# Attention, dense layer and routed experts in one kernel: where the expert weights are split, and 96 turns of the identity

**Trace summary.** The page is one execution under the profiler, slowest core; times in us unless marked ns, Lnnn a source line. Parts: engine busy times, 40 slices in busy tenths (PEclk is TensorE's granted clock), DMA queues, the critical chain, the costliest instruction groups (busy, mean ns, idle before and its releaser), DMA issues.

```text
span 1192.8 us, 17668 instructions
## 1 busy us (share of the span) xinstructions
PE 1122.8 (94%) x5480; PEld 940.1 (79%) x5481; DVE 646.7 (54%) x1025; ACT 607.4 (51%) x991; POOL 511.1 (43%) x374
## 2 busy tenths in 40 slices
PE   4999999999999999999999999993999969999997
PEld 3666666666799999999999999993788857988786
DVE  6888888888355546454645542324441584242441
ACT  5888888887444435544444424322451534242451
POOL 6444555453445324453444422231642476014642
PEclk9999999999999999999999999997899989999999
DMA  2243222223233323325233434512653577125611
GB/s 71 62 125 85 57 58 58 58 58 106 91 107 122 112 80 107 106 82 177 79 106 106 152 133 171 189 56 74 225 188 115 186 275 248 52 92 199 237 40 53
DMA packets 118695, 140.14 MB, mean 117 GB/s; under 512 B 30739, under 2 KB 90643, under 8 KB 118656
## 3 DMA queue, kind: packets, MB, share of 16 engines
q1 hardware_dynamic: 113264, 120.81, 31.3%
q0 software_dynamic: 2800, 11.71, 2.6%
q10 hardware_dynamic: 2592, 7.12, 1.8%
HBM read 124.74 MB, written 16.17 MB: 118 GB/s over the span
## 4 chain that ended last, share of the span: by engine, by line
PE 78%; POOL 8%; DVE 5%; issue 3%; ACT 2%; ACTq 1%; DMA 1%; SPq 0%; POOLq 0%; DVEq 0%
PE banks L1217 12%; POOL w_lo L619 7%; PE banks L1313 7%; PE banks L1320 7%; PE banks L1317 7%; PE banks L1254 7%; PE banks L1256 7%; PE banks L1255 7%; PE banks L1378 5%; PE banks L1179 3%; PE banks L1202 3%; PE banks L1203 3%; ACT w_hi L831 2%; PE banks L1365 2%; PE banks L1367 2%
## 5 line engine op out<-in xcount | busy, mean ns | idle before, releaser
L551 POOL TENSOR_TENSOR wout_lo<-w_raw,wout_hi 128x768 fp32r<-128x768 f32 x64 | 119.2, 1863 | 269.1 <-ACT wout_hi L722 262.9
L619 POOL TENSOR_TENSOR w_lo<-w_raw,w_hi 128x768 fp32r<-128x768 f32 x64 | 135.8, 2155 | 118.0 <-ACT w_hi L835 115.7
L1217 PE MATMUL banks<-prob,v_ones 112*128 112x448 f32 x384 | 167.9, 541 | 0.7 <-ACT even_raw L669 0.7
L938 DVE TENSOR_TENSOR g_raw<-g_raw 128x448 f32<-128x448 f32 x64 | 53.7, 839 | 167.9 <-ACT g_raw L732 167.9
L1313 PE MATMUL banks<-g_hi,wout_lo 128*128 128x448 f32 x384 | 144.0, 375 | 0.0
L1254 PE MATMUL banks<-xhi,win_lo 128*128 128x448 f32 (+1 forms) x384 | 141.0, 367 | 1.1 <-DVE logits L981 1.1
L1317 PE MATMUL banks<-g_lo,wout_hi 128*128 128x448 f32 x384 | 141.9, 369 | 0.0
L1320 PE MATMUL banks<-g_hi,wout_hi 128*128 128x448 f32 x384 | 141.8, 369 | 0.0
L1255 PE MATMUL banks<-xlo,win_hi 128*128 128x448 f32 (+1 forms) x384 | 140.4, 366 | 0.0
L1256 PE MATMUL banks<-xhi,win_hi 128*128 128x448 f32 (+1 forms) x384 | 140.3, 365 | 0.0
L510 POOL TENSOR_TENSOR rrms<-msq,neg_half 112x8 f32<-112x8 f32 x48 | 78.6, 1638 | 127.4 <-DVE msq L872 127.2
(11 more groups left out here) (169 smaller groups left out, 2312.7 us busy)
## 6 DMA issues: line engine op xcount, KB each, us to landing
w_raw<-in_moe_w_in_dram SPq DMA_DIRECT2D x64, 384.0 KB, 4.0
w_raw<-in_moe_w_out_dram SPq DMA_DIRECT2D x64, 384.0 KB, 4.5
w_raw<-in_moe_w_dram SPq DMA_DIRECT2D x48, 512.0 KB, 5.9
w_raw<-in_moe_w_dram SPq DMA_DIRECT2D x64, 384.0 KB, 4.5
xrow<-sorted_rows ACTq DMA_DIRECT2D x18, 386.0 KB, 3.1
qk_raw<-in_q_dram SPq DMA_DIRECT2D x48, 112.0 KB, 2.3
qk_raw<-in_k_dram SPq DMA_DIRECT2D x48, 112.0 KB, 2.2
v_ones<-in_v_dram SPq DMA_DIRECT2D x48, 112.0 KB, 2.5
```

Source lines behind the costliest of these rows:

```text
L551: pool.tensor_tensor(wout_lo[c % 2][:], w_raw[c % RAW][:, 1], wout_hi[c % 2][:].bitcast(F32), ALU.subtract).then_inc(w_out_low, 1)
L619: pool.tensor_tensor(w2_lo[c][:], w2_raw[c][:], w2_hi[c][:].bitcast(F32), ALU.subtract).then_inc(w2_low, 1)
L1217: mm = pe.matmul(weigh, v_ones[r][:, t], prob[m % 3][:, t], start=(t == 0), stop=(t == TB - 1))
```

**Old kernel.**

- median of three runs: 1196.67 us (1195.88 to 1197.43)
- profiled execution: 1194.48 us, span 1192.8 us
- TensorE busy with products: 1122.8 us (94%)
- VectorE, ScalarE, GpSimd busy: 646.7, 607.4, 511.1 us
- chain that ended last: TensorE 78%, GpSimd 8% (7% of it L619), VectorE 5%, issue 3%, ScalarE 2%
- last product of the dense layer: starts at 805.36 us
- VectorE idle before it copies the dense sums out (L1031, at 805.86 us): 4.93 us
- granted TensorE clock from 820 to 830, and from 830 to 840 us: 0.55 and 0.50 of full
- TensorE's waits from 804 us on: for the row load 13.6 us; for L619 on GpSimd 10.2 in 21 waits; for L840 on ScalarE 9.2 in 7; for L1138 on VectorE 7.5 in 4; for L1148 on VectorE 4.7 in 1

**Computes.**

```python
def reference(**kwargs):
    attn_out = _attn_ref(...)            # RMS-normed q and k, softmax(q k') v; 4 x 12 heads, 448 x 64
    x = attn_out.transpose(0, 2, 1, 3).reshape(1792, 768)
    x = relu(x @ w_in) ** 2 @ w_out      # 768 -> 2048 -> 768
    logits = x @ w_gate                  # 8 experts, the best one for each row
    e_idx = np.argmax(logits, axis=1)
    gate_w = softmax(logits)[rows, e_idx]
    eom = sigmoid(x @ w_output_gate)
    for e in range(8):
        mask = e_idx == e
        out[mask] = gate_w[mask, None] * eom[mask, e, None] * (relu(x[mask] @ w1[e]) @ w2[e])
    return out                           # w1[e]: 768 x 1024, w2[e]: 1024 x 768
```

**Change tried.** Each weight piece's high and low part is made in the order in which TensorE uses it. GpSimd makes the low parts of seven of the eight w2 pieces and of one of the twelve half pieces of w1, VectorE the others. For the first expert, w2 is loaded ahead of w1, and both are split during the last dense batch and just behind it. The loop over the tiles of the first expert is written apart. In a tile ScalarE takes the first relu before it scales the result of the tile before, and asks for the next rows one step earlier. TensorE takes three blocks of half B, not two, before it turns half A's hidden values, and turns the identity 96 times between the last batch's rows and the first sorted rows.

```diff
@@ sync
-                    if last and 1 <= c <= KD:
-                        load_w1(0, c - 1)
-                    elif last and KD < c <= KD + C2:
-                        load_w2(0, c - 1 - KD)
+                    if last and 1 <= c <= C2 // 2:
+                        load_w2(0, 2 * c - 2)
+                        load_w2(0, 2 * c - 1)
+                    elif last and C2 // 2 < c <= C2 // 2 + KD:
+                        load_w1(0, c - 1 - C2 // 2)
...
@@ gpsimd
+            def low_w1(e):
+                half, k = POOL_PIECE          # (0, KD - 1)
...
+                pool.tensor_tensor(w1_lo[k][:, cols], w1_raw[k][:, cols], w1_hi[k][:, cols].bitcast(F32),
+                                   ALU.subtract).then_inc(w1_low_pool, len(DVE_PIECES))
...
             def dense_batch(b, post, more):
                 for c in range(C1):
+                    if not more and W2_AT < c <= W2_AT + HALF_C:      # W2_AT = 3
+                        low_w2(0, c - W2_AT - 1)
...
+            pool.wait_ge(up_done, C1 * B)
+            for c in range(HALF_C, POOL_C):                           # POOL_C = C2 - 1
+                low_w2(0, c)
+            low_w1(0)
             wait_rows(B - 1)
             store_rows()
...
-            with pool.Fori(0, E) as e:
+            _, end = tiles_of(pool, 0)
+            with pool.Fori(0, end) as n:
+                store_tile(n)
+            with pool.Fori(1, E) as e:
                 first, end = tiles_of(pool, e)
-                pool.wait_ge(tile_done, first + 1)
-                for c in range(C2):
...
-                    pool.tensor_tensor(w2_lo[c][:], w2_raw[c][:], w2_hi[c][:].bitcast(F32), ALU.subtract).then_inc(w2_low, 1)
+                low_w1(e)
+                for c in range(POOL_C):
+                    low_w2(e, c)
@@ scalar
+            def first_expert(b, c):
+                if W2_AT <= c < W2_AT + HALF_C:
+                    high_w2(0, c - W2_AT)
+                if c >= W1_AT:                                        # W1_AT = C1 - 3
+                    act.wait_ge(w_in_low, C1 * b + c + 1)
+                    act.wait_ge(w_out_low, C1 * b + c + 1)
+                    for k in ((0, 1, 2), (3,), (4, 5))[c - W1_AT]:
+                        high_w1(0, 0, k)
+                        high_w1(0, 1, k)
...
+            def tile(n):
+                act.wait_ge(up_a_done, n + 2)
+                act.activation(h[:, 0:HALF_F], banks[:, UP_A, 0:HALF_F], ACT.Relu).then_inc(h_a_set, 1)
+                scale_half(n)
...
+                read_turned_rows(n + 1)
+                load_rows(n + 2)
+                act.wait_ge(h_b_turned, n + 1)
...
-                for half_done, at in ((up_a_done, 0), (up_b_done, HALF_F)):
-                    act.wait_ge(half_done, first + 1)
-                    for k in range(KD):
...
+                act.wait_ge(up_a_done, first + 1)
+                for k in range(KD):
+                    high_w1(e, 0, k)
+                act.wait_ge(up_b_done, first + 1)
+                high_w1(e, 1, 0)
+                high_w1(e, 1, 1)
                 act.wait_ge(tile_done, first + 1)
-                for c in range(HALF_C):
...
+                high_w2(e, 0)
+                high_w1(e, 1, 2)
+                high_w1(e, 1, 3)
+                high_w2(e, 1)
+                high_w1(e, 1, 4)
+                high_w1(e, 1, 5)
+                high_w2(e, 2)
+                high_w2(e, 3)
@@ vector
+                    if not more and W2_AT + 2 <= c < W2_AT + 2 + HALF_C:
+                        high_w2(0, HALF_C + c - W2_AT - 2)
...
+                else:
+                    dve.wait_ge(up_done, C1 * B)
+                    for half in range(2):
+                        for k in range(KD // 2):
+                            low_w1(0, half, k)
+                    low_w2(0)                                         # the last w2 piece
...
             dense_batch(B - 1, True, False)                           # ends with the copy of the sums
+            for half in range(2):
+                for k in range(KD // 2, KD):
+                    if (half, k) != POOL_PIECE:
+                        low_w1(0, half, k)
             read_logits(B - 1)
...
+                for k in range(KD - 1):
+                    low_w1(e, 0, k)
+                low_w1(e, 1, 0)
+                low_w1(e, 1, 1)
                 dve.wait_ge(tile_done, first + 1)
+                high_w2(e, 4)
+                low_w1(e, 1, 2)
+                low_w1(e, 1, 3)
+                high_w2(e, 5)
+                low_w1(e, 1, 4)
+                low_w1(e, 1, 5)
+                high_w2(e, 6)
+                high_w2(e, 7)
+                low_w2(e)
@@ tensor
+            with pe.Fori(0, 12) as _:
+                for _ in range(8):
+                    pe.transpose(banks[:, 7, 0:P], ident[:], ident[:])
             turn_rows(0)
...
-                    up_block(e, 0, 1)
-                    up_block(e, 1, 1)
+                for k in range(KD // 2):
+                    up_block(e, k, 1)
```

More of the change, by code:

```diff
@@ L138, in attention_moe_kernel @@
         w1_high = sem("w1_high")
-        w1_low = sem("w1_low")
+        w1_low_dve = sem("w1_low_dve")
+        w1_low_pool = sem("w1_low_pool")
         w2_high_act = sem("w2_high_act")
         w2_high_dve = sem("w2_high_dve")
-        w2_low = sem("w2_low")
+        w2_low_pool = sem("w2_low_pool")
+        w2_low_dve = sem("w2_low_dve")
         row_loaded = sem("row_loaded")
@@ L291, in attention_moe_kernel @@
         at[0] = x_tail
-        w2_lo = [lsb(f"w2_lo{c}", [P, DM], F32R) for c in range(6)]
+        w2_lo = {c: lsb(f"w2_lo{c}", [P, DM], F32R) for c in (0, 1, 4, 5, 6, 7)}
         assert at[0] <= layer_base - PAIRS * S * 4
         at[0] = xlo_tail
-        w2_lo += [lsb(f"w2_lo{c}", [P, DM], F32R) for c in range(6, C2)]
+        for c in (2, 3):
+            w2_lo[c] = lsb(f"w2_lo{c}", [P, DM], F32R)
+        assert at[0] <= layer_base - PAIRS * S * 4 + (B - 1) * KD * S * 4
         h = lsb("h", [P, F2])
@@ L314, in attention_moe_kernel @@
         RANK_BANK = 6
+        W1_PIECES = [(half, k) for half in range(2) for k in range(KD)]
+        POOL_PIECE = (0, KD - 1)
+        DVE_PIECES = [p for p in W1_PIECES if p != POOL_PIECE]
+        POOL_C = C2 - 1
+        W2_AT, W1_AT = 3, C1 - 3
         LOGITS_AT, PIECES_AT, RANKS_AT, STORE_AT = 0, 2, 2 + 2 * TB, 4 + 2 * TB
@@ L373, in tiles_of @@
         def tiles_of(eng, e):
-            first = eng.value_load(first_tile[0:1, ds(e, 1)], min_val=0, max_val=TILES - 1)
-            end = eng.value_load(end_tile[0:1, ds(e, 1)], min_val=1, max_val=TILES)
+            if isinstance(e, int) and e == 0:
+                return 0, eng.value_load(end_tile[0:1, 0:1], min_val=1, max_val=TILES)
+            first = eng.value_load(first_tile[0:1, ds(e, 1)], min_val=1, max_val=TILES - 1)
+            end = eng.value_load(end_tile[0:1, ds(e, 1)], min_val=2, max_val=TILES)
             return first, end
@@ L473, in _ @@
             sp.dma_start(xrow[:], sorted_rows[0:BT]).then_inc(row_loaded, 16)
+            sp.wait_ge(w1_low_dve, len(DVE_PIECES))
             with sp.Fori(0, E - 1) as e:
                 for k in range(KD):
-                    sp.wait_ge(w1_low, 2 * KD * e + KD + k + 1)
+                    sp.wait_ge(w1_low_dve, len(DVE_PIECES) * e + DVE_PIECES.index((1, k)) + 1)
+                    if k == KD - 1:
+                        sp.wait_ge(w1_low_pool, len(DVE_PIECES) * e + len(DVE_PIECES))
                     load_w1(e + 1, k)
                 for c in range(C2):
-                    sp.wait_ge(w2_low, C2 * e + c + 1)
+                    if c < POOL_C:
+                        sp.wait_ge(w2_low_pool, POOL_C * e + c + 1)
+                    else:
+                        sp.wait_ge(w2_low_dve, e + 1)
                     load_w2(e + 1, c)
@@ L580, in store_rows, with low_w2 @@
                                             in_=x2rows[:, j], in_offset=None).then_inc(stored[j % 2], 16)
+            def low_w1(e):
+                half, k = POOL_PIECE
+                cols = slice(half * HALF_F, half * HALF_F + HALF_F)
+                if isinstance(e, int):
+                    pool.wait_ge(w1_high, 2 * KD)
+                    pool.wait_ge(down_done, C1 * B)
+                else:
+                    pool.wait_ge(w1_high, 2 * KD * e + W1_PIECES.index(POOL_PIECE) + 1)
+                pool.tensor_tensor(w1_lo[k][:, cols], w1_raw[k][:, cols], w1_hi[k][:, cols].bitcast(F32),
+                                   ALU.subtract).then_inc(w1_low_pool, len(DVE_PIECES))
+            def low_w2(e, c):
+                if c < HALF_C:
+                    pool.wait_ge(w2_high_act, HALF_C * e + c + 1)
+                else:
+                    pool.wait_ge(w2_high_dve, HALF_C * e + c - HALF_C + 1)
+                pool.tensor_tensor(w2_lo[c][:], w2_raw[c][:], w2_hi[c][:].bitcast(F32), ALU.subtract).then_inc(w2_low_pool, 1)
             def dense_batch(b, post, more):
                 for c in range(C1):
```

(148 more changed lines are left out.)

**Outcome.** Change in run time: +4.2%.

The changed kernel takes 1245.57 us (median of four runs, 1244.31 to 1249.82), the kernel before 1196.28 us beside it: a ratio of 1.0418, 95% interval 1.039 to 1.0446. It is 49 us slower, where 29 us less were forecast.

The account below looks back on a forecast made before the run. After the last dense batch work is serial, with TensorE waiting for the last rows, then tiles. Gains 8.2 - 1 + 17.5 + 6 - 1.5 = 29 us, so 1167.5 us from 1196.67, range 1156 to 1181.

Parts of the forecast that it names:

- The step that failed: Later experts: GpSimd starts w2 about 2 us earlier; a change costs 1.0 us, not 4.0; 17 to 18 us gained over six.
- The copy of the dense sums: End of the dense batch: VectorE splits seven pieces before copying the sums out, which may start the copy 1.5 us late.
- The first tile: First expert: with splitting done in the dense batch, it runs 833.1 to 851.3, not to 859.5: 8.2 us gained, less 1.
- The 96 turns of the identity: Before the first sorted rows: should be over by about 828 us; 1 us taken off in case TensorE's clock drops afterwards.
- The other side named beforehand: Slow identities end near 840 us, VectorE-GpSimd collisions delay the copy 5 us, later experts unchanged: about 1201 us; slower, chance 0.05.
- the start of the row load sets it: After the last dense batch: TensorE's wait for the last rows to be sorted, stored and fetched stays; gains lie behind it.
- a tile with its weights ready: Tiles of the experts: one whose weights are already split takes 18.2 us on TensorE.
- the 6 us forecast for the second of them: Change into the second one-tile expert: costs some 10 us; its weights come sooner, so 6 us gained.
- the 3 us to be gained at each of the other changes: Six changes of later experts: 1 us left of the 4.0 us each, 17 to 18 us gained in all.

**Why the prediction was wrong.**

**The step that failed** is that GpSimd could start splitting the second weight matrix about 2 us sooner, beside VectorE, without making either engine's pieces longer, which would bring the cost of a change of experts down from 4 to 1 us and gain 17 to 18 us at six changes. GpSimd did start sooner. By that it met VectorE in the middle of the work that TensorE waits for first. VectorE's subtraction of 128x512 then took 2.3 us instead of 0.6, its cast of 128x768 2.2 instead of 0.5, and an expert of two tiles 49.4 us instead of 40.4: 9 us lost at such a change where 3 were to be gained.

**The main cause of the 49 us** is this mutual exclusion of VectorE and GpSimd at the changes of experts, with the lower clock of TensorE behind the waits that it makes. With a single wait added, which lets GpSimd begin the second matrix of each later expert only behind VectorE's last cast, the changed kernel fell from 1245.57 to 1188.59 us, everything else unchanged. With the later experts' splitting put back whole, order and shares, it took 1190.24 us. With only the order put back the engines still met, and it took 1249.77 us. Of the 54 us that the changed kernel loses behind its first tile, 30 are the same 1568 products at a mean granted clock of 0.88 of full instead of 0.99; with the added wait the clock is 1.00 there. The Trainium skill, on its page "SBUF — State Buffer", section "Who interferes with whom", says that VectorE's second pair of ports is GpSimd's only one and is held exclusively for a whole instruction, and that VectorE meets GpSimd there when it has two inputs in SBUF or runs a copy or cast in a two-port mode. The trace agrees in which instructions are held: the subtractions and casts between SBUF tensors are held up to 2.3 us, about one piece of GpSimd (1.8 us) and their own time, and the subtraction that reads PSUM (128x512) takes 0.69 us right beside GpSimd's run in the kernel before. It does not agree that a wait is over after one instruction: a VectorE instruction of 0.26 us once took 7.17 us, to the end of a run of four of GpSimd's. There the measurement decides.

**What the trace of the kernel before hid, and what it showed.** At six of its seven changes of experts the engines overlap by the timeline too, at no cost to VectorE. At the first tile it was so too: GpSimd's eight pieces took 16.93 us, and VectorE's casts beside them ran at their full speed. These are the timeline's row of the casts and, from the view of the one source line, GpSimd's first piece (shortest, median and longest time in ns, then its start):

```profile
841.89 1.96 DVE L1143 CAST w_hi<-w_raw 128x768 fp32r<-128x768 f32 x4
L619 POOL TENSOR_TENSOR w_lo<-w_raw,w_hi x1: 4372/4372/4372, 841.2 to 841.2; 128x768 fp32r<-128x768 f32 x1
```

I took 16.93 / 8 = 2.1 us for a piece. In truth the first piece took 4.37 us, most of it waiting until VectorE's casts were through, and a piece behind it 1.84. VectorE was there first, and GpSimd waited its run out. A mean over one merged row hid a wait.

At the remaining change, into the second of two one-tile experts, the collision stood in the open, since GpSimd was still splitting the expert before when VectorE began (rows of the timeline: start and length):

```profile
953.54 17.16 DVE L1138 TENSOR_TENSOR w_lo<-w_raw,w_hi 128x512 fp32r<-128x512 f32 x12 [2.28 <-ACT w_hi L831]
960.06 8.89 POOL L619 TENSOR_TENSOR w_lo<-w_raw,w_hi 128x768 fp32r<-128x768 f32 x4 [0.49 <-ACT w_hi L835]
970.62 5.18 DVE L1143 CAST w_hi<-w_raw 128x768 fp32r<-128x768 f32 x4
```

Twelve subtractions and four casts took 17.16 and 5.18 us, where they take 7.31 and 1.96 when VectorE is first, and the tile ended 29.4 us after the one before it, not 22. The prediction booked this change as one that costs some 10 us, of which weights that come sooner would save 6. It cost 7 us more than the others, and that was the price of the collision, which the changed kernel then paid at all seven.

**The copy of the dense sums** was forecast 1.5 us late from this collision. The mechanism was right and its size wrong: it came 4.9 us late. VectorE's square at 799.57 us took 1.80 us and not 0.63, and two of its subtractions 2.3 and 1.75 us. Behind it the gate logits took 9.14 us instead of 5.19, at a granted clock of 0.50 of full, which the sum had not counted. The rows were stored 8.7 us later and not 1.5. With the four pieces that GpSimd splits there moved behind the stores of the rows and the table of tiles, on top of the added wait, the kernel took 1181.32 us, 7.3 us less than with the wait alone.

**The first tile** was to gain 8.2 us less 1. It starts with its weights ready, as forecast, and takes 20.1 us instead of 24.1; the first products ran at half clock for about 3 us in spite of the turned identities. Since it starts 5.5 us later, it ends 1.5 us later than before: the gain was eaten ahead of it. The 96 turns of the identity, forecast to be over by about 828 us, ran until 836.7, with everything ahead of them late, but still before the rows landed; leaving them out gave 1249.55 us, which is not clearly apart from 1245.57.

**The other side named beforehand** was this collision, but priced at 5 us at the end of the dense layer, with the later experts "as they are", for 1201 us and a chance of 0.05. The collision was there to be priced in every place where the change makes the two engines overlap, and I priced it in one.

**What was right**: the splitting can move off the first tile, and the start of the row load sets it. Once the collisions are out of the way, part of the forecast gain is there: with the added wait and GpSimd's four pieces behind the table of tiles, 1181.32 us is 1.2% under the kernel before, where 2.4% had been forecast. Its first tile ran at full clock in 18.5 us, where 18.2 had been forecast for a tile with its weights ready, and ended 6.6 us sooner than before. The two one-tile experts together took 46.1 us instead of 52.0: the 6 us forecast for the second of them are there, but the collision and not late weights was what had to go. With the splitting of the later experts put back whole the two take 51.7 us. That term's number came out by luck.

**What was not there** are the 3 us to be gained at each of the other changes. With the added wait two-tile experts are 40.2 us apart, 0.2 us less than before: GpSimd's seven pieces of 1.8 us, begun behind VectorE's last cast, set that pace. With the splitting of the later experts put back whole they are 39.4 us apart, so about 1 us of the 3 is there from the rest of the change, the new order of steps in a tile.

**What to carry to other kernels.**

Where GpSimd subtracts SBUF tensors while VectorE subtracts or casts SBUF tensors, treat the two as one engine when you add up a stretch. Starting GpSimd's share sooner sped nothing up here, and it lengthened what VectorE had on the critical path. Put GpSimd's run behind VectorE's urgent one, by a wait if need be; a wait there was worth 57 us here. When a merged row is longer than its count times the shortest instruction, look at the single instructions before you use its mean. When one of several like stretches costs more than the others, find out why before you book it as a gain.

**What the runs showed of the hardware.**

- **The engine that is held may wait for more than one instruction.** In the kernel before, GpSimd's first piece waited out VectorE's casts and took 4.35 us at one change of experts, 1.84 us alone. With GpSimd's four pieces of the first expert moved just behind the stores of the last rows, a VectorE tensor_scalar on 112x192, 0.26 us alone, took 7.17 us, to the end of GpSimd's run of four pieces. In the changed kernel, in contrast, the two took turns one by one: seven pieces of GpSimd and VectorE's at 2.1 to 2.3 us each. What decides between a run held and taking turns is not settled.
- **GpSimd's own times hardly show it.** At the later experts GpSimd's w2 pieces averaged 2.16 us in the kernel before, 2.18 in the changed one and 1.97 with the added wait. VectorE's w1 pieces averaged 0.80, 1.38 and 0.90 us, its casts 0.66, 1.37 and 0.55.
- **The clock fell with the waits.** Its mean over the kernel was 0.986 before, 0.954 after and 0.992 with the added wait. In these runs a wait so cost more than its length, as with the gate logits (9.14 against 5.19 us) and with the products behind the first tile (330.8 against 301.0 us). What lowers it is not settled: with GpSimd's four pieces moved behind the table it was 0.55 from 810 to 820 us behind a wait of only 0.7 us.
